# A three-part fp32 kernel on one NeuronCore: its first stage rewritten, with chunks across the sequences, attention output made transposed in 32-row strips, and weights loaded in place

## The chip, the cores and the metric

The kernel runs on one core of one Trainium2 chip, as one program. The metric is the device time in microseconds of that core, from the first to the last instruction; lower is better. TensorE (PE in the rows) multiplies, VectorE (DVE), ScalarE (ACT) and GpSimd (POOL) do the elementwise work, and SyncE (SP) issues most of the transfers between the chip's memory and SBUF. PEld is TensorE's weight load, which runs beside its matmuls.

## What is computed

Three steps follow each other. The first is a linear attention with a decaying state, for 4 sequences of 768 tokens and 8 heads of 48:

```python
batch, n_heads, seq, head_dim = (4, 8, 768, 48)
for t in range(S):
    kt, vt, rt = (k[:, :, t], v[:, :, t], r[:, :, t])
    cur = np.einsum('bhd,bhe->bhde', u[None] * kt, vt)
    y[:, :, t] = np.einsum('bhd,bhde->bhe', rt, state + cur)
    state = w[None, :, :, None] * state + np.einsum('bhd,bhe->bhde', kt, vt)
```

The second takes y as 3072 rows of 384, multiplies by `w_in` (384 x 2048), applies a smooth ramp, and multiplies by `w_out` (2048 x 384):

```python
h = x @ w_in
g = np.where(pos, h, np.where(neg, 0.0, (h + beta) ** 2 / (4.0 * beta)))   # pos: h >= 1, neg: h <= -1
return (g @ w_out).astype(np.float32)
```

The third normalises the rows, scores them against 8 expert vectors, and gives each row to its best expert, two matmuls with a relu between, scaled by the gate's weight. Everything is fp32.

## The kernel before

`build` runs three stages. `stage_ab` is the attention, the ramp's two matmuls and the logits of the experts. `stage_general` is a slow path that a flag (`wide`) switches off for these inputs. `stage_rc` is the experts, and runs the (expert, chunk) pairs that have rows. Only `stage_ab` is rewritten; `stage_rc` changes in the order in which it stores rows.

**Tiles and chunks.** A tile is 128 tokens of one sequence, 24 in all (`NTILE`), 6 in each sequence. A chunk is 4 tiles, 512 tokens, 6 in all (`NC`). Before, the tiles run through sequence 0, then 1, 2 and 3, and a chunk is four tiles that follow each other, so each tile needs the state of the tile ahead of it; `keep` clears the state at a sequence's end.

**The attention of a tile.** VectorE scales r and k by tables of powers of the decay (`scale`, L526 and L529). TensorE turns both (`turn_rk`, 8 transposes, L670), ScalarE copies the results to `rT` and `kT` (L389). TensorE makes the scores of each head (`scores`, L684): even heads lie in rows 0 to 47 and odd heads in rows 64 to 111 of `kT` and `rT`, and the two use different halves of the array's rows. VectorE masks the scores (`causal`, L541). Then TensorE makes the state's update (`update`, L695) and the output (`make_y`): 4 matmuls from the state (L705) and 8 from the masked scores (L708), tokens in the rows and 48 or 96 columns wide. A token's own term is not in the masked scores: GpSimd multiplies r, u and k (L338, L340), VectorE sums (`own_sum`, L535), GpSimd multiplies v by the sum (`own_y`, L347), and VectorE adds it to the output (L557). The finished output of a chunk is turned (`turn_y`, 12 transposes, L718) and split into a high fp32r part (ScalarE, L395) and the rest (VectorE, L562), which makes `x0T`, the second step's operand.

An fp32 matmul stands in the rows as two MATMUL instructions and two LDWEIGHTS. The large matmuls run instead in fp32r on values split in two, three passes per product (`PASSES`).

**The second step of a chunk.** For each of 16 blocks f of 128 hidden columns: 9 matmuls into `h_ps` (L791), the ramp in five elementwise steps that alternate between VectorE and ScalarE (L623, L428, L429, L627, then the split L434, L617), and 9 matmuls into `x_ps` (`down`, L780), two blocks behind. The attention of the next chunk's tile j is laid between these blocks: `turn_rk` after block 4j, `scores` after 4j+1, `update` and `make_y` after 4j+2. `turn_y` stands between `down(13)` and `down(14)`. The logits of the chunk before are made in block 7 (L727, L730) and turned in block 8 (L741); chunk 0 runs them too, on nothing.

**What sets the order.** Each engine's program is written out by hand; counters (`wait`, `raises`) tie them. Chunks 0 to 3 are a loop of two iterations with two chunks in each, chunks 4 and 5 are written out.

**Ahead of chunk 0** the first four tiles are made, in two sets of buffers and banks (`first_tiles`). The weights of the second step come in 10 pieces through `xbuf` (2 buffers); each piece is split by ScalarE (`split_hi`, L383) and by VectorE or GpSimd (`piece_lo`, L257), and only then is the next loaded (`load_piece`).

## Time and profile before

| | |
|---|---|
| median of 3 runs | 862.66 us (858.47 to 866.45) |
| the profiled execution's own span | 865.1 us |
| PE busy | 809.6 us, 94% of the span |
| DVE, ACT, POOL busy | 48%, 35%, 13% |
| chain that ended last | PE 24%, DVE 1%, the rest near 0 (the part that could be followed) |
| waits in the first 560 us, longest in total | POOL for DVE 398.1 us, ACT for DVE 229.7 us, DVE for PE 146.4 us |

The times of the profile are of one execution, and 2.4 us above the median. In the page, a long wait of an engine that is not the bottleneck costs nothing: here the elementwise engines wait for each other and for TensorE, and TensorE waits for little.

### The profile page before, as it was taken

How to read it: one execution, taken by the hardware profiler on the slowest of the kernel's cores; microseconds unless marked ns; L12 is line 12 of the kernel's file. 1: busy time of each engine (PE TensorE's matmuls, PEld its weight loads, DVE VectorE, ACT ScalarE, POOL GpSimd, SP SyncE). 2: the span in 40 equal slices, each digit the busy share in tenths (PEclk: the TensorE clock that was granted, in tenths of full speed). 3: DMA queues.
4: the chain of work that ended last, by engine and by line, in shares of the span. 5: the costliest groups of instructions: out<-in, count | busy, mean ns of one | idle time of the engine just before them, and what ended most of it. 6: DMA issues, size and time to landing. Idle time of an engine off the chain costs nothing. (4 is left out here: it accounts for less than half of the span.)

```text
span 865.1 us, 11994 instructions
## 1 busy us (share of the span) xinstructions
PE 809.6 (94%) x4252; PEld 676.2 (78%) x4253; DVE 416.6 (48%) x703; ACT 299.5 (35%) x487; POOL 112.5 (13%) x121
## 2 busy tenths in 40 slices
PE   3997999999998999999999999999927999999996
PEld 2995878887886878887888868877706999988995
DVE  6565445555455545565456645454434432232231
ACT  2135334443345333453335433453423221121120
POOL 4344111101111111101011110000024000000000
PEclk9998899999999999999999999999967999999998
DMA  5263111111111111111012100000035022022021
GB/s 131 77 177 101 28 28 28 28 47 28 28 28 58 28 28 28 36 53 22 20 28 63 22 9 1 38 1 1 0 112 183 2 73 73 1 74 73 0 73 36
DMA packets 86875, 40.32 MB, mean 47 GB/s; under 512 B 76440, under 2 KB 84256, under 8 KB 86816
## 3 DMA queue, kind: packets, MB, share of 16 engines
q1 hardware_dynamic: 85504, 34.81, 15.6%
q10 hardware_dynamic: 1312, 4.73, 1.4%
q8 instruction: 36, 0.59, 0.3%
q14 instruction: 23, 0.19, 0.1%
HBM read 30.10 MB, written 9.44 MB: 46 GB/s over the span
## 5 line engine op out<-in xcount | busy, mean ns | idle before, releaser
L780 PE MATMUL x_ps<-g_p,wout_p 128*128 128x512 f32 x864 | 220.1, 400 | 0.3 <-DVE g_p L617 0.3
L791 PE MATMUL h_ps<-x0T,win_p 128*128 128x512 f32 x864 | 215.7, 395 | 4.4 <-DVE x0T L562 3.0
L791 PEld LDWEIGHTS h_ps<-x0T,win_p 128*128 128x128 f32 x864 | 162.2, 189 | 39.4 <-issue 5.2
L780 PEld LDWEIGHTS x_ps<-g_p,wout_p 128*128 128x128 f32 x864 | 158.8, 190 | 39.1 <-issue 5.1
L428 ACT ACTIVATE above<-h_ps,minus_one 128x512 f32<-128x512 f32 x96 | 66.0, 687 | 255.2 <-DVE mid L623 250.0
L623 DVE TENSOR_SCALAR mid<-h_ps 128x512 f32<-128x512 f32 x96 | 66.2, 690 | 164.2 <-PE h_ps L791 163.7
L1327 PE MATMUL ch_ps<-x_p,w_p 128*128 128x512 f32 x432 | 108.9, 400 | 11.9 <-DVE w_p L1393 11.9
L1316 PE MATMUL cy_ps<-w_p,h_p 128*128 128x384 f32 x576 | 107.8, 337 | 0.0
L627 DVE TENSOR_TENSOR mid<-mid,above 128x512 f32<-128x512 f32 x96 | 70.3, 732 | 76.3 <-ACT mid L429 76.3
L1316 PEld LDWEIGHTS cy_ps<-w_p,h_p 128*128 128x128 f32 x576 | 102.0, 188 | 4.0 <-issue 0.4
L1327 PEld LDWEIGHTS ch_ps<-x_p,w_p 128*128 128x128 f32 x432 | 82.2, 192 | 28.1 <-issue 12.6
L1405 DVE SCALAR_TENSOR_TENSOR h_p<-ch_ps,h_p 128x512 fp32r<-128x512 f32 x48 | 33.2, 691 | 123.1 <-ACT h_p L1273 123.1
L1273 ACT ACTIVATE h_p<-ch_ps 128x512 fp32r<-128x512 f32 x48 | 28.7, 597 | 157.9 <-PE ch_ps L1327 157.9
L434 ACT ACTIVATE g_p<-mid 128x512 fp32r<-128x512 f32 x96 | 60.7, 632 | 60.4 <-DVE mid L627 59.9
L347 POOL TENSOR_TENSOR y_now<-rkv,q 128x384 f32<-128x384 f32 x24 | 22.4, 932 | 419.0 <-DVE q L535 398.1
L617 DVE TENSOR_TENSOR g_p<-mid,g_p 128x512 fp32r<-128x512 f32 x96 | 67.5, 703 | 2.0 <-ACT g_p L434 1.8
L429 ACT ACTIVATE mid<-mid,half_col 128x512 f32<-128x512 f32 x96 | 68.3, 712 | 0.0
L708 PE MATMUL a_ps<-rkv,sc_m 128*128 128x48 f32 x352 | 46.9, 291 | 0.0
L708 PEld LDWEIGHTS a_ps<-rkv,sc_m 128*128 128x128 f32 x352 | 46.1, 211 | 0.0
L695 PEld LDWEIGHTS a_ps<-rkv,ks 128*128 128x128 f32 x176 | 24.2, 204 | 8.8 <-issue 7.6
L684 PEld LDWEIGHTS a_ps<-rT,kT 48*128 48x128 f32 x352 | 23.0, 200 | 10.0 <-issue 5.5
L338 POOL TENSOR_TENSOR ruk<-rkv,u_rep 128x384 f32<-128x384 f32 x24 | 30.1, 1255 | 4.0 <-DMA rkv<-in_k 4.0
(177 smaller groups left out, 625.1 us busy)
## 6 DMA issues: line engine op xcount, KB each, us to landing
xr<-xT_scratch SPq DMA_DIRECT2D x8, 768.0 KB, 4.7
rkv<-in_r SPq DMA_DIRECT2D x24, 192.0 KB, 2.9
rkv<-in_k SPq DMA_DIRECT2D x24, 192.0 KB, 3.3
rkv<-in_v SPq DMA_DIRECT2D x24, 192.0 KB, 2.7
xT_scratch<-xbuf ACTq DMA_DIRECT2D x6, 768.0 KB, 3.3
out<-acc SPq DMA_DIRECT2D x12, 384.0 KB, 2.5
xbuf<-in_moe_w_in SPq DMA_DIRECT2D x6, 512.0 KB, 4.8
xbuf<-in_moe_w_out SPq DMA_DIRECT2D x4, 768.0 KB, 4.9
```

Source lines behind the costliest of these rows:

```text
L428: raises(act.activation(above[:, f % 2], h_ps[f % 2][:, :], ACT.Relu, bias=minus_one[:, :]), "over")
L429: raises(act.activation(mid[:, f % NM], mid[:, f % NM], ACT.Square, bias=half_col[:, :], scale=0.5), "squared")
L434: raises(act.activation(g_p[:, f % NG, 0], mid[:, f % NM], ACT.Copy), "g_hi")
L617: raises(dve.tensor_tensor(g_p[:, f % NG, 1], mid[:, f % NM], g_p[:, f % NG, 0].bitcast(FP32), ALU.subtract), "g_lo")
L623: raises(dve.tensor_scalar(mid[:, f % NM], h_ps[f % 2][:, :], -1.0, 1.0, ALU.max, ALU.min), "clamped")
L627: raises(dve.tensor_tensor(mid[:, f % NM], mid[:, f % NM], above[:, f % 2], ALU.add), "g_sum")
L708: last = pe.matmul(a.banks[1][:, h * D:(h + 1) * D], a.sc_m[:, h % 2, (h // 2) * P:(h // 2 + 1) * P], v[:, h], start=False, stop=(h == H - ...
L780: last = pe.matmul(x_ps[kk][:, :], wout_p[:, a, at:at + P], g_p[:, f % NG, b], start=(f == 0 and n == 0), stop=(f == NF1 - 1 and n == 2))
L791: last = pe.matmul(h_ps[f % 2][:, :], win_p[:, a, kk * F1 + f * P:kk * F1 + (f + 1) * P], x0T[:, par, b, kk], start=(kk == 0 and n == 0), ...
L1316: last = pe.matmul(y_ps[t][:, 0:HD], h_p[:, f % NH, a, t * P:(t + 1) * P], w2_p[:, b, f], start=(f == 0 and n == 0), stop=(f == NF2 - 1 an ...
L1327: last = pe.matmul(h_ps[f % 2][:, :], w1_p[:, a, kk, f * P:(f + 1) * P], x_p[:, par, b, kk], start=(kk == 0 and n == 0), stop=(kk == KD - ...
L1405: raises(dve.scalar_tensor_tensor(h_p[:, f % NH, 1], h_ps[f % 2][:, :], 0.0, h_p[:, f % NH, 0].bitcast(FP32), ALU.max, ALU.subtract), "h_lo")
```

## The change

**Order of tiles.** The tiles run across the sequences: tile it is position it // 4 of sequence it % 4, a chunk is one tile of each sequence, and each sequence has a state of its own (`state[:, b]`). The first four tiles have no state behind them. The second step's rows come out in another order, and `stage_rc` stores them by it. `keep` is gone.

**Output transposed, in strips.** `make_y` makes the output with the features in the rows: 32 features a matmul, 128 tokens wide, at rows 0, 32, 64 or 96 of the bank. 48 features of a head are a strip of 32 and a half strip of 16; the half strips of two heads share a strip, for which GpSimd copies the rest of v beside zeros (`vz`). Per tile 12 matmuls from the state (none in the first four tiles) and 16 from the scores. `turn_y` is gone; ScalarE and VectorE split the bank directly (`rows_y`, `rows_low`). The rows of `w_in` are permuted to fit, by 24 transfers of 32 rows.

**Own term in the diagonal.** GpSimd writes ident times the own sum over all 128 x 1024 scores (`own_diagonal`), VectorE copies the scores above it by a mask with COPY_PREDICATED (`causal`). `own_y` and the sum L557 are gone.

**Weights in place.** Four quarters of each matrix land where their low part will stand; the low part is written over them. All are issued by SP behind the first tiles' r, k and v, and wait for nothing. The splits of the later quarters stand in blocks 1 to 5 of chunk 0.

**Loops written out**; chunk 0 has no logits of a chunk before it; the small steps on the expert vectors stand later.

The core of the diff:

```diff
-                def make_y(it, par, a):
-
-                    v = rkv[:, par, 2]
-                    wait(pe, "stated", it - 1)
-                    for pr in range(NPAIR):
-                        cols = slice(pr * 2 * D, (pr + 1) * 2 * D)
-                        pe.matmul(a.banks[1][:, cols], a.rT[:, pr * P:(pr + 1) * P], state[:, cols],
-                                  start=(pr == 0), stop=False, skip_group_check=True)
-                    for h in range(H):
-                        last = pe.matmul(a.banks[1][:, h * D:(h + 1) * D], a.sc_m[:, h % 2, (h // 2) * P:(h // 2 + 1) * P],
-                                         v[:, h], start=False, stop=(h == H - 1), skip_group_check=True)
+                def make_y(it, a):
+
+                    n, b = it // B, it % B
+                    v, rest = rkv[:, b, 2], vz[:, it % 2]
+                    y = a.banks[1]
+
+                    def strip(kk, s):
+                        return y[s * HALF:(s + 1) * HALF, kk * P:(kk + 1) * P]
+
+                    wait(pe, "vz_done", it)
+                    if n:
+                        wait(pe, "stated", it - B)
+                        st = state[:, b].rearrange("p (q s e) -> p q s e", q=NPAIR, s=3)
+                        for kk in range(2):
+                            for s in range(4):
+                                h = 4 * kk + s
+                                pe.matmul(strip(kk, s), st[:, h // 2, h % 2 * 2], a.rT[:, (h // 2) * P:(h // 2 + 1) * P],
+                                          start=(kk == 0), stop=False, skip_group_check=True)
...
+                    for kk in range(2):
+                        for s in range(4):
+                            h = 4 * kk + s
+                            pe.matmul(strip(kk, s), v[:, h, h % 2 * REST:h % 2 * REST + HALF], a.sc_m[:, h, :],
+                                      start=(n == 0 and kk == 0), stop=False, skip_group_check=True)
...
-                def turn_y(c):
...
+                def own_diagonal(it, a, lag):
 
                     wait(pool, "q_ready", it)
-                    v_here(pool, it, par)
-                    wait(pool, "y_out", it - 1)
-                    raises(pool.tensor_tensor(y_now[:, :, :], rkv[:, par, 2],
...
+                    wait(pool, "y_done", it - lag)
+                    raises(pool.tensor_tensor(a.sc_m[:, :, :],
+                                              ident[:, :].rearrange("p (o t) -> p o t", o=1).broadcast_to([P, H, P]),
+                                              q[:, it % 2].rearrange("p (h o) -> p h o", o=1).broadcast_to([P, H, P]),
+                                              ALU.mult), "diag_done")
...
+                        raises(dve.copy_predicated(a.sc_m[:, odd::2, :], mask[:, :, :].bitcast(INT32),
+                                                   a.banks[odd][:, :].rearrange("p (h t) -> p h t", h=NPAIR)), "masked")
...
+                            sp.dma_start(win_raw[s * HALF:(s + 1) * HALF, some, kk, :],
+                                         w_strips[pr, strip][:, some, :]).then_inc(win_loaded[i], 16)
```

How the instructions move. First TensorE in chunk 0, from block 2's attention to the next `down`; `a_ps` are the attention's banks. Before:

```order
L695 MATMUL a_ps<-rkv,ks 128x96 x4
L705 MATMUL a_ps<-state,rT 128x96 x4
L708 MATMUL a_ps<-rkv,sc_m 128x48 x8
L224 ISA
L780 MATMUL x_ps<-g_p,wout_p 128x512 x9
```

and now:

```order
L692 MATMUL a_ps<-rkv,ks 128x96 x4
L712 MATMUL a_ps<-rT,state 32x128 x8
L715 MATMUL a_ps<-rT,state 32x128 x4
L720 MATMUL a_ps<-sc_m,rkv 32x128 x8
L725 MATMUL a_ps<-sc_m,vz 32x128 x8
L792 MATMUL x_ps<-g_p,wout_hi 128x512 x2
```

Twelve matmuls of 128 rows became 28 of 32 rows, in the same place, and each is wider.

Second, TensorE ahead of chunk 0, from the first scores on; set a is `rs`, `rT` and `a_ps`, set b is now `rs_b` and `h_ps` (before `mid`, `xbuf` and `h_ps`). Before:

```order
L684 MATMUL a_ps<-rT,kT 128x128 x8
L757 MATMUL l_ps<-ident,mid 128x8 x3
L758 MATMUL l_ps<-in_range,ones 1x3
L695 MATMUL a_ps<-rkv,ks 128x96 x4
L684 MATMUL h_ps<-xbuf 128x128 x8
L705 MATMUL a_ps<-state,rT 128x96 x4
L708 MATMUL a_ps<-rkv,sc_m 128x48 x8
L670 MATMUL x_ps<-ident,rs 128x128 x4
```

and now:

```order
L682 MATMUL a_ps<-rT,kT 128x128 x8
L682 MATMUL h_ps<-rT_b,kT_b 128x128 x8
L692 MATMUL a_ps<-rkv,ks 128x96 x4
L720 MATMUL a_ps<-sc_m,rkv 32x128 x8
L725 MATMUL a_ps<-sc_m,vz 32x128 x8
L670 MATMUL x_ps<-ident,rs 128x128 x4
L670 MATMUL x_ps<-ident,ks 128x128 x4
L692 MATMUL h_ps<-rkv,ks_b 128x96 x4
```

The scores of two tiles now stand together, the state's matmuls are gone, and the turn of the expert vectors (L757) has moved into chunk 0.

Third, VectorE between the last split of x0 and its first clamp of chunk 0 (L623 before, L630 now); `x0T` is the second step's operand. Before:

```order
L562 TENSOR_TENSOR x0T<-a_ps,x0T 128x512 x2
L562 TENSOR_TENSOR x0T<-l_ps,x0T 128x512
L231 UNCONDITIONAL_BRANCH
L231 ISA
L623 TENSOR_SCALAR mid<-h_ps 128x512
```

and now (`L94` to `L499` are the small steps on the expert vectors, of which the first and last rows stand here):

```order
L548 TENSOR_TENSOR x0T<-h_ps,x0T 128x3x128
L94 TENSOR_SCALAR e_root<-e_root 8x1
...
L499 TENSOR_SCALAR mid<-mid,e_inv,tau_e 8x384
L511 TENSOR_TENSOR rs<-rkv,tab_r 128x8x48
L515 TENSOR_TENSOR ks<-rkv,tab_k 128x8x48
L520 TENSOR_REDUCE q<-ruk 128x8
L244 TENSOR_TENSOR wout_lo<-wout_raw,wout_hi 128x1536
L630 TENSOR_SCALAR mid<-h_ps 128x512
```

Fourteen instructions now stand between x0 and the first clamp, where there was none.

## Rows read from the trace of the kernel before

**Rows 1.** Windows by stage: PE, PEld, DVE, ACT, POOL busy (x instructions), PEclk, DMA, GB/s

```profile
68.20:172.40 104.20, 101.15 (x537) 82.68 (x538) 55.05 (x87) 41.40 (x66) 19.59 (x15) 0.93 0.17 36
269.20:365.50 96.30, 94.73 (x536) 77.38 (x537) 52.58 (x87) 38.38 (x64) 12.45 (x12) 1.00 0.15 34
556.20:632.00 75.80, 75.50 (x313) 55.54 (x311) 33.80 (x52) 36.36 (x59) 0.00 (x0) 1.00 0.05 21
632.00:865.00 233.00, 204.81 (x1015) 184.03 (x1014) 75.21 (x130) 47.67 (x80) 15.03 (x20) 0.94 0.18 62
```

**Rows 2.** Timeline of PE, chunk 1: start us, us, engine, line, operation

```profile
219.42 0.60 PE L670 MATMUL a_ps<-ident,rs 128*128 128x128 f32 x4
219.86 0.60 PE L670 MATMUL a_ps<-ident,ks 128*128 128x128 f32 x4
...
225.06 1.16 PE L684 MATMUL a_ps<-rT,kT 48*128 48x128 f32 x16
...
231.23 1.06 PE L705 MATMUL a_ps<-state,rT 128*128 128x96 f32 x8
232.12 1.91 PE L708 MATMUL a_ps<-rkv,sc_m 128*128 128x48 f32 x16
233.85 2.32 PE L780 MATMUL x_ps<-g_p,wout_p 128*128 128x512 f32 x9
```

**Rows 3.** Timeline of all engines where chunk 3 follows chunk 2

```profile
360.09 1.03 PE L718 MATMUL a_ps<-ident,y_sb 128*128 128x128 f32 x8
...
361.31 4.38 PE L780 MATMUL x_ps<-g_p,wout_p 128*128 128x512 f32 x18
...
361.84 0.68 DVE L617 TENSOR_TENSOR g_p<-mid,g_p 128x512 fp32r<-128x512 f32 x1
...
362.45 0.54 DVE L535 TENSOR_REDUCE q<-ruk 128x8 f32<-128x384 f32 x1
...
365.53 2.21 PE L791 MATMUL h_ps<-x0T,win_p 128*128 128x512 f32 x9
```

**Rows 4.** Timeline of PE, chunk 0, blocks 7 and 8

```profile
116.38 2.74 PE L727 MATMUL l_ps<-xbuf,en_t 128*9 128x512 f32 x6
118.96 1.02 PE L730 MATMUL l_ps<-xbuf,norm_col 128*9 128x512 f32 x2
119.91 2.34 PE L780 MATMUL x_ps<-g_p,wout_p 128*128 128x512 f32 x9
```

**Rows 5.** Timeline ahead of chunk 0: one tile's matmuls

```profile
15.48 1.12 PE L670 MATMUL x_ps<-ident,rs 128*128 128x128 f32 x4 [1.24 <-DVE ks L529]
...
20.10 2.08 PE L684 MATMUL a_ps<-rT,kT 48*128 48x128 f32 x16
...
23.75 1.99 PE L695 MATMUL a_ps<-rkv,ks 128*128 128x96 f32 x8 [1.03 <-DVE sc_m L541]
...
29.49 3.54 PE L708 MATMUL a_ps<-rkv,sc_m 128*128 128x48 f32 x16
```

**Rows 6.** Timeline: VectorE's small steps on the expert vectors, first and last

```profile
16.74 0.13 DVE L109 TENSOR_SCALAR e_root<-e_root 8x1 f32<-8x1 f32 x1
...
20.07 0.47 DVE L511 TENSOR_SCALAR mid<-mid,e_inv,tau_e 8x384 f32<-8x384 f32 x1
```

**Rows 7.** Timeline of PE at the start of chunk 0

```profile
68.25 3.70 PE L791 MATMUL h_ps<-x0T,win_p 128*128 128x512 f32 x9 [3.01 <-DVE x0T L562]
...
81.54 0.66 PE L695 MATMUL a_ps<-rkv,ks 128*128 128x96 f32 x4 [2.74 <-DVE sc_m L541]
```

**Rows 8.** Groups of instructions by shape: busy us, mean ns, idle before

```profile
L541 DVE TENSOR_TENSOR sc_m<-a_ps,mask 128x512 f32<-128x512 f32 x44 | 28.2, 681 | 0.3 <-PE a_ps L684 0.3
...
L257 DVE TENSOR_TENSOR wout_p<-xbuf,wout_p 128x1536 fp32r<-128x1536 f32 x2 | 4.0, 2066 | 0.0
```

**Rows 9.** The same, POOL

```profile
L257 POOL TENSOR_TENSOR win_p<-xbuf,win_p 128x1024 fp32r<-128x1024 f32 x3 | 7.0, 2348 | 6.1 <-ACT win_p L383 6.1
```

**Rows 10.** Window of the first loads (columns as in rows 1)

```profile
8.00:10.00 2.00, 0.00 (x0) 0.00 (x0) 1.86 (x5) 0.00 (x0) 1.44 (x2) 1.00 1.05 317
```

778 lines of the change are left out of this document (406 added, 372 removed).

## Prediction

> **What bounds the kernel now.** I read the windows by stage first. From 68.2 us on, four of the six chunks take about 96 us, of which TensorE is busy 94.7; chunk 0 takes 104.2 and chunk 5, which has no attention beside it, 75.8; the experts take the last 233 [rows 1]. VectorE is busy in 52.6 of 96.3 us. So from 68 to 632 us the time is what TensorE issues, and a microsecond taken from its list is a microsecond of the kernel. Ahead of 68.2 it is otherwise: TensorE issues the attention of four tiles, one behind the other, at about twice the duration that the same instructions have later: 16 instructions of L708 take 3.54 us there and 1.91 in chunk 1 [rows 2, 5]. The profile's granted clock doesn't show it there, the durations do: they are those of 1.2 GHz beside 2.4. The experts are not touched: the pairs that run are those with rows, and I expect none more or fewer.
>
> **Part 1, the output in strips.** Before, a tile's output is 24 instructions from 231.23 to 233.85, 2.62 us, or 0.11 each, whether 96 or 48 columns wide [rows 2]: the weight load of 128 columns sets the pace. Now it is 28 matmuls, 56 instructions, each with 32 weight columns and 128 moving ones. No row has a 32-column instruction. The bounds: if strips don't overlap, each costs what a transposition of 128 columns costs, four from 219.42 to 219.86, 0.11 us [rows 2]; 56 make 6.2 us. If the four strips of a group run together, 14 steps of 0.11 make 1.54. Nearest is L684, whose even and odd heads use different halves of the array: 16 instructions, each 128 columns wide, in 1.16 us, where 16 apart would be 1.75 [rows 2]. That is 8 steps of 0.11 and 0.28 for entering, leaving and the last one's tail. So halves of rows do overlap, though both passes of one matmul stand ahead of the other half's in the program. I take the same for the four strips of columns, with 0.2 for entering and leaving: 1.54 + 0.2 = 1.74, or 0.88 less a tile; I use 0.85. Twenty tiles stand beside the second step, so 17 us.
>
> The Trainium skill (TensorE: Matmul & The Clock Gate, Part 3) gives 2.38x for three column tiles, measured, and says that a weight load overlaps a running matmul only where the row group differs. The strips of one column group all share the row group. By the first figure the sum stays as it is; if the second rule also holds for strips, the time is rival B's. No row here has a column strip. TensorEngine Tiling (Array Packing), Key Properties, has the engine drain when the mode changes; the 0.28 of L684 agrees with a cost of that sort.
>
> **Part 2, the turn of y.** It takes 360.09 to 361.31, 1.22 us [rows 3], five times. But it is also cover: `down(15)` needs the low part of block 15. VectorE's order now puts own_sum (0.54) ahead of that low part, which ran 361.84 to 362.52 [rows 3]; now it would end at about 363.1. `down(13)` ends at 360.1 and `down(14)`, half of the 4.2 us up to 365.53, at 362.2, so TensorE waits some 0.9 us. Of 1.22 only 0.3 is gained a chunk, 1.5 in all.
>
> **Part 3, logits of nothing.** Chunk 0 loses L727 and L730, 116.38 to 119.91, 3.5 us, and with the turn of block 8 about 3.9 [rows 4]. On TensorE's path, all gained.
>
> **Part 4, the start.** TensorE's chain of transposes starts at 15.48 [rows 5]; I put it at 13.5, since the tables no longer wait behind the squares of the expert vectors. Per tile at that clock: turns 2 x 1.06 = 2.1, scores 2.1, update 1.9 [rows 5], output without the state's part: 32 instructions, 8 steps of 0.21, 1.7. Four tiles: 4 x 7.8 = 31.2. Before, a tile cost 2.1 + 2.1 + 1.9 + 2.0 + 3.5 = 11.6. To this come waits. GpSimd's diagonal is 1024 elements a row; the subtraction of the same size takes 2.35 us [rows 9]. Lower bound 1.7 (no reading of two full operands), upper 3.5 beside VectorE. For tiles 0 and 1 it stands behind own_sum, and the masks wait for it, 2 to 3 us together. The mask by COPY_PREDICATED has no row; I take that of L541, 0.68 a piece [rows 8], lower bound 0.4, upper 1.2. h of block 0 then starts at about 13.5 + 31.2 + 2.8 = 47.5, against 68.25 [rows 7].
>
> VectorE isn't free then: the ten small steps, 16.74 to 20.54, 3.8 us [rows 6], scaling and own_sum of tile 4, 1.6, and a low part of 1536 columns, 2.07 [rows 8], put its first clamp at about 54.9; before, it was where h ended, 68.25 + 3.70 = 71.95 [rows 7]. So the chunk begins in earnest 17 us earlier. In it, chunk 0's 8 us above its neighbours [rows 1] are a wait of 2.74 [rows 7] and stretches at the half clock. I put them down to GpSimd's low parts beside VectorE, 2.35 us and more each [rows 9]; now five splits stand in blocks 1 to 5 instead, on ScalarE, VectorE and GpSimd. VectorE has some 40 of 96 us free [rows 1] and TensorE two blocks of slack, so I give back 3 of the 8. The start is worth 20 us.
>
> **What hides the rest.** The rank of transfers: 12 of r, k, v (2.4 MB) and 6.3 MB of weights without any wait. In the first loads the queue moved 317 GB/s at a full share of its engines [rows 10]; 8.7 MB are 28 us at that rate, 44 at 200 GB/s. Tile 4's r and k, which VectorE needs at about 51, stand behind them all on SP. So the cover is 5 to 20 us. GpSimd's diagonal in a later tile has two blocks (8 us) until the mask needs it. The mask itself stands on the path only at the first blocks of a chunk, where there is no `down` to cover it: at 1.2 us a piece it would cost 1 us a chunk, 5 in all. `rows_low` and `next_state` have a `down` and an h (4.2 us) as cover.
>
> **Sum.** 20 (start) + 17 (strips) + 1.5 (turn of y) + 3.9 (logits) = 42.4. From the profiled 865.1 this leaves 822.7; the median runs are 2.4 below, so 820.
>
> **Rivals.** A, my forecast, four strips together: 820, between 804 (masks and waits cheaper, no half clock in chunk 0: start 28, and 0.3 more a tile) and 836 (COPY_PREDICATED dear, diagonal 3.5 us, half clock again). Chance 0.73.
>
> B, the slower one: strips run one after the other, for instance because a strip's weight load waits for the strip ahead. A tile is then 6.2 + 0.2 instead of 2.62, 3.8 more where I have 0.85 less: 20 x 4.65 = 93 worse than A, and 4 x 5.1 = 20 at the start's clock: about 930. It decides from 43 us of loss on: with 20 tiles and the start, from about 3.6 us a tile. For it: no row with a column strip, and three or four moving operands of all 128 rows at once that halves of rows don't need. Against it: L684. Chance 0.14, by L684 against the rest.
>
> C, strips overlap by twos, as in-order issue of two passes each would give: 28 steps of 0.11, 3.3 us a tile, 1.5 more than A twenty times and 1.7 four times: 857. Against it: L684's passes don't keep to program order, or its 8 pairs wouldn't fit in 1.16. Chance 0.08.
>
> D, the strips as in A, but the transfers are late: 8.7 MB at 130 GB/s, under half of [rows 10], as 24 transfers of 32 rows and the small pieces of r, k and v might give, end at 69, VectorE's scaling of tile 4 waits, and the start gains nothing: 840 to 845. Chance 0.05.
>
> **Numbers.** The range takes A and C, from 804 to 858; outside are B, and A's edge below. A measurement of this kernel tells about 1% from no change, so faster is below 854, slower above 871. A and D are faster (0.73 + 0.05), C is split, 0.03 faster and 0.05 same; B is slower, with 0.01 for mishaps not priced here.
>
> **What would show it.** In the profile after: the strips' 56 instructions from the first L712 to `down` in 1.7 us (6.4 under B, 3.3 under C), first starts some ns apart; the first h at 47 to 48 and the first clamp near 55; chunks 1 to 4 at 92 to 93 us; a wait of about 1 us ahead of `down(15)`; chunk 5 and the experts as before. I am wrong if chunks 1 to 4 are above 96, if the first h is later than 55, or if SP's transfer of tile 4's r lands behind 51.

## The result, and the profile after

The changed kernel takes 818.68 us (median of 4 runs, 818.09 to 820.48), the kernel before 861.99 us: 0.9508 of it, with a 95% interval of 0.9452 to 0.9564. The forecast was 820. The profiled execution has a span of 816.3 us, 48.8 less than that of the profiled execution before, where 42.4 were forecast. The median moved by 43.3: the profiled span of before lies 3.1 above its median, that of after 2.4 below its own. So the two profiled executions lie 5.5 us further apart than the medians, the one at the slow end of its spread and the other at the fast end of its own. Against the medians the sum of 42.4 is off by 0.9 us and the time is right within 0.2%; against the two traces the sum is 6.4 too small. The rest of this document takes the steps apart by these two traces, so up to 5.5 us of what it finds beyond the forecast may be the pick of executions and not the change.

The windows by stage of the kernel after, with the columns of [rows 1]. The first is the start, then chunks 0, 1 and 4, chunk 5 with the last logits, and the experts:

```profile
0.00:43.20 43.20, 25.03 (x261) 20.55 (x262) 27.97 (x61) 11.81 (x19) 23.56 (x43) 0.88 0.96 211
43.20:140.10 96.90, 88.75 (x645) 71.71 (x646) 74.66 (x100) 46.10 (x69) 39.24 (x29) 0.98 0.29 52
140.10:231.80 91.70, 90.17 (x654) 71.38 (x653) 54.26 (x84) 39.47 (x67) 19.32 (x21) 1.00 0.16 35
...
415.10:506.20 91.10, 90.19 (x654) 71.36 (x653) 52.13 (x81) 39.48 (x67) 13.42 (x15) 1.00 0.02 10
506.20:583.00 76.80, 75.72 (x315) 55.61 (x313) 34.49 (x53) 36.35 (x59) 0.00 (x0) 1.00 0.05 21
583.00:816.00 233.00, 204.98 (x1014) 184.22 (x1014) 74.47 (x129) 47.73 (x80) 15.09 (x20) 0.94 0.18 62
```

TensorE is still the bound from chunk 1 on: 90.2 of 91.7 us. It issues more instructions a chunk than before (654 against 536 in [rows 1]) in less time. In chunk 0 it is busy for 88.8 of 96.9, so 8 us of waits stand there, and in the start it is busy for 25 of 43.

| stretch | before | after | gain |
|---|---|---|---|
| to the first block of chunk 0 | 68.25 | 43.20 | 25.0 |
| chunk 0 | 104.2 | 96.9 | 7.3 |
| chunk 1 | 96.8 | 91.7 | 5.1 |
| chunk 2 | 96.3 | 91.6 | 4.7 |
| chunks 3 and 4 together | 190.7 | 182.8 | 7.9 |
| chunk 5, to its last h | 61.9 | 61.9 | 0 |
| from there to the end | 247.0 | 248.2 | -1.2 |

The times are those of the first matmul of each chunk's block 0 in the two traces. The gains sum to 48.8.

The strips themselves, in the timeline of TensorE in chunk 1 (start us, us, engine, line, operation):

```profile
149.45 1.10 PE L692 MATMUL a_ps<-rkv,ks 128*128 128x96 f32 x8 [0.60 <-DVE sc_m L527]
150.48 0.65 PE L712 MATMUL a_ps<-rT,state 128*32 128x128 f32 x16
150.94 0.40 PE L715 MATMUL a_ps<-rT,state 128*32 128x128 f32 x8
151.16 0.62 PE L720 MATMUL a_ps<-sc_m,rkv 128*32 128x128 f32 x16
151.59 0.62 PE L725 MATMUL a_ps<-sc_m,vz 128*32 128x128 f32 x16
```

These are the 56 instructions of one tile's output: from 150.48 to the first `down` behind them they take 1.66 us, against 2.62 for 24 instructions in [rows 2].

The chunk's end, TensorE and VectorE, to be read beside [rows 3]:

```profile
136.74 0.55 DVE L520 TENSOR_REDUCE q<-ruk 128x8 f32<-128x384 f32 x1
...
137.20 0.68 DVE L621 TENSOR_TENSOR g_p<-mid,g_p 128x512 fp32r<-128x512 f32 x1
...
137.94 0.73 PE L792 MATMUL x_ps<-g_p,wout_hi 128*128 128x512 f32 x2 [0.76 <-DVE g_p L621]
```

VectorE makes the sum of own terms, then the low part of block 15, and TensorE waits 0.76 us for that, as forecast (0.9).

And what the forecast did not have: two waits of TensorE in chunk 0, and VectorE and GpSimd at the second of them.

```profile
45.80 1.00 POOL L318 TENSOR_TENSOR ruk<-rkv,u_rep 128x384 f32<-128x384 f32 x1 [10.85 <-DMA rkv<-in_k]
45.82 1.40 DVE L511 TENSOR_TENSOR rs<-rkv,tab_r 128x384 f32<-128x384 f32 x1 [0.61 <-DMA rkv<-in_k]
...
47.14 1.34 DVE L515 TENSOR_TENSOR ks<-rkv,tab_k 128x384 f32<-128x384 f32 x1
...
48.54 0.66 PE L670 MATMUL a_ps<-ident,rs 128*128 128x128 f32 x4 [3.00 <-DVE ks L515]
...
64.32 3.50 POOL L244 TENSOR_TENSOR wout_lo<-wout_raw,wout_hi 128x1536 fp32r<-128x1536 f32 x1 [11.95 <-ACT wout_hi L379]
...
64.36 3.87 DVE L542 TENSOR_TENSOR state<-sum_t,w_step 128x384 f32<-128x384 f32 x1
...
72.40 0.66 PE L670 MATMUL a_ps<-ident,rs 128*128 128x128 f32 x4 [3.20 <-DVE ks L515]
```

The first wait (3.0 us) is for tile 4's scaled k: its r and k landed only at 45.8, five microseconds ahead of the 51 at which the forecast needed them, but the chunk was there earlier than forecast. VectorE itself waited only 0.61 us for them. Its two scalings then took 1.40 and 1.34 us, where the same two take 0.56 and 0.55 in a run below whose data come earlier: GpSimd's product starts on the same data at the same moment. The second (3.2 us) ends behind an addition of VectorE of 384 columns that takes 3.87 us. In the run without GpSimd's low parts, below, it takes 0.56. It starts 0.04 us behind GpSimd's low part and ends 0.4 us behind it.

### The profile page after: what moved, and what is told of

It reads as the page before. It is cut to its first block and busy times, and to the rows that moved or that the text cites. A ratio compares the mean times of both kernels' runs of the same rounds, so it can differ in the third digit from the quotient of the medians.

```text
span 816.3 us, 12482 instructions
## 1 busy us (share of the span) xinstructions
PE 755.1 (92%) x4840; PEld 617.5 (76%) x4841; DVE 426.5 (52%) x676; ACT 299.8 (37%) x489; POOL 149.2 (18%) x166
## 5 line engine op out<-in xcount | busy, mean ns | idle before, releaser
L792 PE MATMUL x_ps<-g_p,wout_hi 128*128 128x512 f32 x576 | 184.7, 402 | 3.5 <-DVE g_p L621 3.2
L806 PE MATMUL h_ps<-x0T,win_hi 128*128 128x512 f32 x576 | 180.3, 394 | 1.2 <-DVE x0T L548 1.2
L630 DVE TENSOR_SCALAR mid<-h_ps 128x512 f32<-128x512 f32 x96 | 66.2, 689 | 131.7 <-PE h_ps L806 131.5
L792 PEld LDWEIGHTS x_ps<-g_p,wout_hi 128*128 128x128 f32 x576 | 103.4, 188 | 35.3 <-issue 8.1
L806 PEld LDWEIGHTS h_ps<-x0T,win_hi 128*128 128x128 f32 x576 | 107.5, 189 | 24.0 <-DVE x0T L548 1.5
L806 PE MATMUL h_ps<-x0T,win_lo 128*128 128x512 f32 x288 | 113.0, 392 | 0.0
L792 PE MATMUL x_ps<-g_p,wout_lo 128*128 128x512 f32 x288 | 112.6, 391 | 0.0
L334 POOL TENSOR_TENSOR sc_m<-ident,q 128x1024 f32<-128x1024 f32 x22 | 46.2, 2102 | 306.9 <-DVE q L520 306.9
L621 DVE TENSOR_TENSOR g_p<-mid,g_p 128x512 fp32r<-128x512 f32 x96 | 81.5, 849 | 1.7 <-ACT g_p L438 1.4
L806 PEld LDWEIGHTS h_ps<-x0T,win_lo 128*128 128x128 f32 x288 | 54.4, 189 | 11.5
L792 PEld LDWEIGHTS x_ps<-g_p,wout_lo 128*128 128x128 f32 x288 | 54.1, 188 | 11.8
L318 POOL TENSOR_TENSOR ruk<-rkv,u_rep 128x384 f32<-128x384 f32 x24 | 29.1, 1214 | 16.6 <-DMA rkv<-in_k 10.9
## 6 DMA issues: line engine op xcount, KB each, us to landing
wout_raw<-in_moe_w_out SPq DMA_DIRECT2D x4, 768.0 KB, 13.3
```

Of the source, the lines that this page charges most:

```text
L334: raises(pool.tensor_tensor(a.sc_m[:, :, :], ident[:, :].rearrange("p (o t) -> p o t", o=1).broadcast_to([P, H, P]), q[:, it % 2].rearrang ...
L621: raises(dve.tensor_tensor(g_p[:, f % NG, 1], mid[:, f % NM], g_p[:, f % NG, 0].bitcast(FP32), ALU.subtract), "g_lo")
L630: raises(dve.tensor_scalar(mid[:, f % NM], h_ps[f % 2][:, :], -1.0, 1.0, ALU.max, ALU.min), "clamped")
L792: last = pe.matmul(x_ps[kk][:, :], (wout_hi, wout_lo)[a][:, f, cols], g_p[:, f % NG, b], start=(f == 0 and n == 0), stop=(f == NF1 - 1 and ...
L806: last = pe.matmul(h_ps[f % 2][:, :], (win_hi, win_lo)[a][:, f // QF, kk, cols], x0T[:, c % 2, b, kk], start=(kk == 0 and n == 0), stop=(k ...
```

## The experiments

Times of TensorE's waits are those of one profiled execution for each run; medians are of 4 runs or more. The first runs of changed kernels are compared with the 818.68 us above, the later ones with a second run of the changed kernel.

### The strips: in turn, and all in one place

`make_y` walks round the four strips inside each group of products. Here the strip is the outer loop:

```diff
-                        for kk in range(2):
-                            for s in range(4):
-                                h = 4 * kk + s
-                                pe.matmul(strip(kk, s), st[...], a.rT[...], ...)
+                    for s in range(4):
+                        if n:
+                            for kk in range(2):
+                                h = 4 * kk + s
+                                pe.matmul(strip(kk, s), st[...], a.rT[...], ...)
...
```

> The changed kernel, but the 56 instructions of an output tile are issued strip by strip (14 in a row to one strip of 32 columns of the array, then the next strip) and no longer round the four strips. Same work. Theory (instructions overlap only with neighbours that write another strip): the tile's output goes from 1.66 us to nearly the price of one strip at a time, 56 x 0.11 = about 6.2 us, so +4.5 us on each of 20 tiles = +90 us, about 910 us. Rival (the array looks further ahead, or what made the step cheap is only the short 32-column weight load and not the overlap): the tile's output stays within 0.3 us of 1.66, time 815 to 825 us.

Measured: 882.58 us (882.27 to 882.98), 63.9 above the changed kernel. Neither number was right. Chunk 1, in its windows:

```profile
151.90:256.90 105.00, 103.47 (x653) 84.73 (x652) 53.92 (x84) 39.82 (x67) 19.20 (x21) 1.00 0.14 31
```

That is 13.3 us more a chunk, 3.3 a tile: the output takes 5.0 us instead of 1.7. The timeline shows why it is neither 1.7 nor 6.2:

```profile
162.27 0.62 PE L713 MATMUL a_ps<-rT,state 128*32 128x128 f32 x4
...
163.38 0.27 PE L723 MATMUL a_ps<-sc_m,vz 128*32 128x128 f32 x1
163.39 0.30 PE L713 MATMUL a_ps<-rT,state 128*32 128x128 f32 x1
163.49 0.27 PE L723 MATMUL a_ps<-sc_m,vz 128*32 128x128 f32 x1
163.52 0.27 PE L713 MATMUL a_ps<-rT,state 128*32 128x128 f32 x1
...
164.51 0.30 PE L713 MATMUL a_ps<-rT,state 128*32 128x128 f32 x1
```

L723 is the end of a strip, L713 the beginning of the next, and their instructions alternate: the next strip starts when four of this one are still to come. A strip begins every 1.12 us, where 14 instructions at 0.11 would be 1.54. So TensorE does take the next strip's work ahead, but only some four instructions ahead. Going round the strips, an instruction for another strip always stands within two of the last, and all four keep going; with 14 in a row it mostly doesn't. The run also answers a rival: inside a strip the eight instructions of L713 and L719 take 0.11 us each though they write different columns of the bank by pairs, so it is the strip that they share, and not the place in the bank, that keeps them apart.

In the second run all strips write rows 0 to 31:

```diff
-                        return y[s * HALF:(s + 1) * HALF, kk * P:(kk + 1) * P]
+                        return y[0:HALF, kk * P:(kk + 1) * P]
```

> The changed kernel, but all 56 instructions of an output tile write the same 32 rows, so all use the same 32 columns of the array (this leaves three quarters of the attention's output unwritten; the amount of work is the same). Theory (the four strips run together, and this is most of what makes the new form cheap): one at a time at 0.11 us each is 6.2 us per tile against 1.66, +4.5 us x 20 tiles in the chunks, and +2 to 5 us in the start: 908 to 930 us. Rival (an instruction of 32 output rows is cheap by itself, 1.66/56 = 0.03 us, whatever its columns): no change, 815 to 825 us. If this and the run with the strips one after the other agree within 1%, the overlap is only between neighbours.

The run as a whole took 2357.17 us and says nothing: rows that were never written send tokens to more experts, and the experts' stage has 3456 matmuls of one form where it had 432. The first stage can be read alone, since its work does not depend on the values. Chunk 1's window and one tile in it:

```profile
156.40:266.30 109.90, 108.38 (x653) 89.62 (x652) 53.94 (x84) 39.79 (x67) 19.20 (x21) 1.00 0.13 29
```

```profile
166.74 1.94 PE L712 MATMUL a_ps<-rT,state 128*32 128x128 f32 x16
168.51 1.04 PE L715 MATMUL a_ps<-rT,state 128*32 128x128 f32 x8
169.38 1.91 PE L720 MATMUL a_ps<-sc_m,rkv 128*32 128x128 f32 x16
171.13 1.91 PE L725 MATMUL a_ps<-sc_m,vz 128*32 128x128 f32 x16
172.97 0.74 PE L792 MATMUL x_ps<-g_p,wout_hi 128*128 128x512 f32 x2
```

From 166.74 to 172.97 are 6.23 us for 56 instructions, 0.111 each, as expected to the hundredth. The chunk is 18.2 us longer, 4.55 a tile. The last h of chunk 5 starts at 657.5 instead of 568.1, 89.4 later, against the expectation's 90 for the chunks with 2 to 5 more for the start, and against rival B's 93 with 20 more for the start. The start gives only 3.4 of it (first block at 46.63), and chunk 0 another 12.9. So 32 output columns by themselves save nothing: the price of one instruction stays 0.11 us, and all of the gain is in the overlap of the four strips.

### The loop, written out in the kernel before

```diff
-            with eng.Fori(0, NC // 2 - 1) as m:
-                for par in range(2):
-                    body(m * 2 + par, par, True, False)
+            for m in range(NC // 2 - 1):
+                for par in range(2):
+                    body(m * 2 + par, par, True, False)
```

> The kernel before, with its loop over pairs of chunks written out (the only edit); the attention and the weights are as before. Theory (part of the unforecast gain is the loop's back edge, 1.4 us of idle TensorE at 267.8 us and 1.2 us in the first blocks of chunk 2, which the changed kernel does not have since it has no loop): 2.0 to 3.0 us faster than before, 0.9965 to 0.9977 of it. Rival (the back edge is hidden, and these idle stretches come from the queue of TensorE or from transfers and stay): within 0.5 us of before, and the idle at about 267.8 stays.

Measured: 862.15 us (856.14 to 864.35, 12 runs) against 859.66 (857.01 to 866.67, 17 runs), ratio 1.0005 with an interval of 0.9973 to 1.0037. The expected 0.9965 to 0.9977 and no change both touch that interval, so the times decide nothing: single runs of the kernel before spread over 9.7 us. The traces do. Where chunk 2 follows chunk 1, in the kernel before:

```profile
269.22 2.33 PE L791 MATMUL h_ps<-x0T,win_p 128*128 128x512 f32 x9 [1.38 <-issue]
...
275.77 1.16 PE L684 MATMUL a_ps<-rT,kT 48*128 48x128 f32 x16 [1.27 <-ACT kT L389]
```

and with the loop written out:

```profile
267.61 2.21 PE L791 MATMUL h_ps<-x0T,win_p 128*128 128x512 f32 x9
...
272.91 1.16 PE L684 MATMUL a_ps<-rT,kT 48*128 48x128 f32 x16
```

Both waits are gone. Chunks 1 and 2 take 95.3 us each, where they took 96.8 and 96.3, together 2.5 us less. That is the gain of the changed kernel in chunks 1 and 2 that strips and turn don't account for. It is shown by one trace of each; that it shortens the median is not.

### The logits of nothing, taken from the kernel before

On top of the loop written out, the blocks of chunk 0 that make the logits of a chunk that does not exist are left out:

```diff
-                        if f == L_SLOT:
+                        if c and f == L_SLOT:
                             make_logits(c - 1, 1 - par)
```

> The kernel before with its loop written out, and without the logits that it makes in chunk 0 for a chunk that does not exist (10 instructions of TensorE, and what VectorE and ScalarE do for them). Theory (the change's term of 3.9 us for this is right, and the block where they stand is bound by TensorE): chunk 0 is 3.5 to 4.3 us shorter than with the loop written out alone (where it is 104.0 us from its first block to chunk 1's), so about 99.9 us. Rival (the clock's half level and the wait for the masks in that chunk swallow it): less than 2 us shorter.

Chunk 0 in its windows, without the logits and, second, of the run before this with them:

```profile
66.10:161.10 95.00, 92.78 (x525) 78.46 (x526) 53.97 (x83) 40.30 (x63) 20.01 (x14) 0.97 0.18 39
```

```profile
68.30:172.30 104.00, 101.15 (x537) 82.57 (x538) 55.15 (x87) 41.62 (x66) 19.54 (x14) 0.93 0.17 36
```

It is 9.0 us shorter, not 3.5 to 4.3. The granted clock of the chunk is 0.97 where it was 0.93. With the logits, TensorE is at 1.2 GHz, by the granted clock, from 68.7 to 72.1 and from 82.4 to 92.6 us; without them, to 71.3 us and then no more in this chunk. The second stretch lies ahead of block 7, where the logits stand, and TensorE's own list is the same up to there. What its clock did there is known, why is not: the starts of the two executions had their lower levels at other places too. By half of 8.4 us at the lower level the clock is worth 4.2 of the 9.0, the wait for the first masks 0.6, and the rest, 4.2, fits the 3.9 of the logits.

The median nevertheless is 861.44 us, 1.0019 of the kernel before (0.998 to 1.0057). In the trace, 9.0 us are gained in chunk 0 and 2.2 ahead of it, where nothing was edited, and 7.6 are lost later, in front of the first matmul of the experts:

```profile
637.19 7.77 POOL L1234 MEMSET acc<- 128x9216 f32 x1
```

```profile
637.20 0.35 DVE L1396 TENSOR_REDUCE den<-diff 128x24 f32<-128x192 f32 x1 [0.43 <-ACT diff L1257]
637.59 7.41 DVE L1397 TENSOR_SCALAR den<-den 128x24 f32<-128x24 f32 x1
```

An operation of 24 columns takes 7.41 us. GpSimd's clearing of `acc` started 0.4 us ahead of it, and both end at 645.0. With the loop alone written out, the same operation takes 0.22 us: the clearing starts at 648.94, behind the last of these steps. Nothing in that stage was edited; only the two engines' arrival there moved against each other. It looks the same as VectorE's 3.87 us in the changed kernel, but no run edits it.

### The start without pairs

TensorE takes the first four tiles one behind the other:

```diff
-                turn_rk(0, set_a, first_turn[0], True)
-                turn_rk(1, set_b, first_turn[1], True)
-                scores(0, set_a, True)
-                scores(1, set_b, True)
...
+                for b, (a, banks) in enumerate(((set_a, first_turn[0]), (set_b, first_turn[1])) * 2):
+                    turn_rk(b, a, banks, True)
+                    scores(b, a, True)
+                    update(b, a)
+                    make_y(b, a)
```

> The changed kernel, but in the start TensorE takes the first four tiles one after the other (turn, scores, update, output, then the next tile) where the change works them in pairs with two sets of buffers; the other engines keep their order. Theory (the pairs are what hides each tile's chain of turn, copy, scores, masks, update): each tile waits for ScalarE's two copies and VectorE's two masks, about 9.5 us a tile instead of 7.5, first block of chunk 0 at 50 to 53 us where it is at 43.2, time 825 to 829 us. Rival (the start is bound by VectorE's own queue, whose results end every wait of TensorE there, so TensorE's order matters little): first block at most 3 us later, time 817 to 822 us.

Measured: 829.62 us (829.18 to 829.88), 10.9 above the changed kernel. The first block of chunk 0 is at 56.7 us, 13.5 later, and so later than the theory's 50 to 53, and the time is just above its 825 to 829; chunk 0 makes up 1.3 of it. The window of the start:

```profile
0.00:56.70 56.70, 31.82 (x262) 25.41 (x263) 28.89 (x61) 11.68 (x19) 27.15 (x47) 0.79 0.91 196
```

Of the 13.5 us, 6.8 are TensorE's busy time: 31.8 us for the same instructions that take 25.0 in the changed kernel. The granted clock of the start is 0.79 against 0.88: it is 0.5 for 17.1 us, from 29.5 on, and again from 50 us to the first block, where the changed kernel has 10.2 us in all. The column shows 1.00 ahead of the first of these stretches in either kernel, though the durations are those of 1.2 GHz there too: four transposes take 1.06 us in the changed kernel from 12.4 to 16.0, and here they and what follows have such durations from 13.2 to about 26. The other 6.7 are waits, now for masks and for copies, up to 3.5 us each. The theory had only the waits. What it missed is that TensorE also ran the tiles slower; that the waits between them are why is not shown.

### The changed kernel again, and three waits taken away one by one

> The changed kernel once more, unedited, on the chip that runs the next three, so that these are compared with it and not with a run on another chip. Expected: 817 to 821 us, TensorE's waits at the same places (3.0 us ahead of tile 4's turn, 3.2 us ahead of tile 5's, 0.76 us ahead of the last down block of chunks 0 to 3).

Measured: 819.19 us (818.86 to 819.80). The waits are where they were: 2.45 us ahead of tile 4's turn, 3.20 ahead of tile 5's, 0.76 four times ahead of `down(15)`. One thing differs: the first block of chunk 0 is at 44.9, not 43.2, with 13.6 us of the start at 1.2 GHz where the other execution had 10.2. The same kernel, then, moves by 1.7 us in its start. The kernel before, whose start nobody edited, has its first block at 68.25, 68.28 and 66.12 us in three traces.

**The low part of block 15** goes ahead of `scale_k` and the sum (in chunks 4 and 5 it stays):

```diff
                             scale_r(it + 1, set_a, 1)
+                            if f == NF1 - 1:
+                                g_low(f)
                             scale_k(it + 1, set_a, 1)
                             own_sum(it + 1)
```

> The changed kernel, but VectorE makes the low part of block 15 between the two scalings of the next tile, ahead of the sum of its own terms, and no longer after it. Theory (the 0.76 us that TensorE waits ahead of down(15) at the end of chunks 0 to 3 is VectorE's queue, and this is what was left of the turn's 2.6 us): the four waits go, 4 x 0.76 = 3.0 us less than the changed kernel. Rival (the wait moves: the low part comes 1.5 us earlier, but the scaled k and the sum of the next tile come 0.85 us later, so the turn of the next tile or its masks wait): the sum of TensorE's idle time in chunks 0 to 3 stays within 0.5 us, time within 0.5 us of the changed kernel.

Measured: 816.76 us (816.41 to 817.54), 2.4 less than the changed kernel. Chunk 1's window:

```profile
141.20:232.20 91.00, 90.11 (x653) 71.35 (x652) 54.39 (x84) 39.37 (x67) 18.83 (x21) 1.00 0.16 36
```

The 0.76 us are gone from all four chunk ends, and a chunk is 0.65 us shorter. The theory holds, and almost all of the 3.0 us arrives.

**Tile 4's transfers** are issued ahead of the last three quarters of `w_out`:

```diff
+                load_rk(B)
+                load_v(B)
                 for i in range(1, NQ):
                     load_wout(i)
-                for it in range(B, NTILE):
+                for it in range(B + 1, NTILE):
```

> The changed kernel, but tile 4's r, k and v are issued ahead of the last three quarters of w_out. Theory (TensorE's 3.0 us ahead of tile 4's turn is half transfer, half VectorE's queue: the data landed at about 45.8 us, VectorE is free of the embedding's rows at 45.2 us, so once the data is early the scaling starts 0.6 us earlier): the wait falls from 3.0 to 2.4 us, time 0 to 1 us less. Rival (the transfer alone holds it: forecast D in small): the wait falls below 1 us, time 2 to 3 us less. Third way (w_out's quarters come late instead): a new wait of TensorE ahead of down(4) or down(8) of chunk 0, of 2 us or more.

Measured: 815.85 us (815.20 to 817.80), 3.3 less. GpSimd, which needs the same data, starts on it at 39.98 instead of 45.80, and the wait of TensorE is 0.78 us. No wait ahead of `down(4)` or `down(8)` appears. So the rival's forecast holds: with the data early, the wait is nearly gone. But its mechanism had a second part. VectorE waited 0.6 us for the data in the first trace of the changed kernel; its two scalings take 0.56 and 0.55 us here, where they took 1.40 and 1.34 beside GpSimd's product. Of the 2.2 us by which TensorE's wait shrank against that trace, 0.6 are the transfer's lateness and 1.6 the collision that it brought about. Of the 3.3 us, chunk 0 has 1.3 (95.7 us against 97.0) and the start 1.5 (first block at 43.4), which the edit does not explain and which lies within what the start moves by itself.

**GpSimd makes no low parts**; VectorE makes them in blocks 6, 8 and 10:

```diff
-                    if it < B + 2:
-                        wout_low(pool, 2 + it - B)
-                    elif it == B + 2:
-                        win_low(pool, 3)
...
+                        if c == 0 and f in (6, 10):
+                            wout_low(dve, 2 + (f > 6))
+                        if c == 0 and f == 8:
+                            win_low(dve, 3)
```

> The changed kernel, but GpSimd makes no low parts of the weights (3 instructions of 2.3 to 3.5 us); VectorE makes them in blocks 6, 8 and 10 of chunk 0. Theory (TensorE's 3.2 us ahead of tile 5's turn at 69.2 us is VectorE's new state, 3.87 us instead of about 0.6 because GpSimd's low part ran beside it): VectorE's new state of tile 4 takes under 1 us, the wait of 3.2 us goes, time 2.5 to 3.2 us less. Rival (the duration is VectorE's own and comes from something else, or the added 3 low parts of about 1.7 us on VectorE delay blocks 6 to 10 by as much): the sum of TensorE's waits in chunk 0 stays within 1 us.

Measured: 815.26 us (814.75 to 817.26), 3.9 less. VectorE's addition:

```profile
65.55 0.56 DVE L538 TENSOR_TENSOR state<-sum_t,w_step 128x384 f32<-128x384 f32 x1
```

It takes 0.56 us, and the wait of 3.2 us ahead of tile 5's turn is gone: the theory holds. But the gain in chunk 0 is only 0.7 us (96.3 against 97.0): its first block came at 42.0, 2.9 us earlier than in the second run of the changed kernel, and the wait for tile 4's data, which lands when it lands, grew from 2.45 to 4.72 us. The cause of the wait is shown; the sum of 3.9 us is largely the start's own movement, 2.9 in the trace.

### All together

The fourth edit, new here, puts the ten small steps on the expert vectors behind tile 4's scaling:

```diff
-                emb_rows()
                 scale_r(B, set_a, 2)
                 scale_k(B, set_a, 2)
                 own_sum(B)
+                emb_rows()
```

> The changed kernel with four edits at once: VectorE's low part of block 15 ahead of the sum of own terms, tile 4's transfers ahead of the last three quarters of w_out, GpSimd without low parts, and (new) VectorE's rows of the embedding (10 small steps, 2.1 us) behind the scaling of tile 4 and no longer ahead of it. Theory (the three waits found are apart from each other, so their gains of 2.4, 3.3 and 3.9 us add, and with the data early the scaling follows the last rows at once, 2.1 us earlier): 819.2 - 2.4 - 3.3 - 3.9 = 809.6 us, with up to 1.0 us more for the order of the rows, 808.5 to 810.5 us. Rival (part of the last two gains was the phase of TensorE's clock in the start, since the first block came 1.5 to 2.9 us earlier in their traces for no wait that the edit touches): 811 to 814 us.

Measured: 811.67 us (809.71 to 813.90). The gain is 7.5 us and not 9.6: the median is in the rival's range. The profiled execution is the fastest of the four. In it, the windows of the start and of chunk 0:

```profile
0.00:42.10 42.10, 24.74 (x262) 20.47 (x263) 28.39 (x61) 11.97 (x19) 26.16 (x47) 0.88 0.91 188
42.10:134.90 92.80, 88.65 (x645) 71.86 (x646) 72.30 (x104) 46.16 (x69) 24.06 (x21) 0.98 0.31 64
```

Chunk 0 is 4.2 us shorter than in the changed kernel's second run, and the chunks 1 to 3 are 0.6 shorter each. That is what the edits touch, 6.0 us; the start, 2.8 us earlier, was again at its better place. By the traces two of the three runs had been credited with a start that happened to be early, by 1.5 and by 2.9 us (that of the run with block 15's low part was at 44.9, like the changed kernel's), and it was counted twice in the sum. That this is the 2.1 us missing from the median fits, but is not shown. A new wait of 1.8 us also appears in chunk 0, for the expert vectors that the fourth edit put later.

**The start's order** is changed on GpSimd, and in the same way VectorE scales tile 2 ahead of its sum and squares the expert vectors later:

```diff
                 own_diagonal(0, set_a, 2)
-                rest_of_v(1)
-                own_weight(2)
                 own_diagonal(1, set_b, 2)
+                rest_of_v(1)
+                own_weight(2)
```

> As the kernel with four edits, and the start's order changed on two engines: GpSimd makes tile 1's diagonal right behind tile 0's, ahead of the product for tile 2; VectorE scales tile 2 right behind tile 1's masks, ahead of its sum, and squares the embedding after tile 3's sum. Theory (the start is bound by VectorE's and GpSimd's queues and not by transfers or TensorE): tile 2's turn starts at 22 to 23 us where it is at 25, the first block of chunk 0 at 39 to 41 us, 2 to 3 us less than the four edits alone. Rival (the clock or VectorE's 4.6 us for the step's table, beside GpSimd, holds tiles 2 and 3 anyway): first block within 1 us of the four edits alone, same time within 1 us.

Measured: 812.65 us (810.89 to 813.99), no gain, as the rival has it. Tile 2's turn does start at 22.98, as expected, but tile 3's waits 5.51 us where it waited 1.39, and the first block is at 43.3:

```profile
24.69 4.72 DVE L590 TENSOR_SCALAR w_step<-ones,wcol 64x48 f32<-64x48 f32 x8 [1.30 <-POOL wcol L356]
...
30.86 0.55 DVE L513 TENSOR_TENSOR ks_b<-rkv,tab_k 128x384 f32<-128x384 f32 x1
```

Eight small operations of VectorE, 4.72 us together beside GpSimd, stand ahead of tile 3's scaling. What was gained for tile 2 is waited for at tile 3. The last run removes that:

```diff
+                scale_r(3, set_b, 2)
+                scale_k(3, set_b, 2)
                 dve.wait_ge(stepped, 7)
                 for odd in range(2):
                     rows = slice(DP * odd, DP * odd + DP)
-                    for pr in range(NPAIR):
-                        last = dve.tensor_scalar(w_step[rows, pr, ...], ones[rows, 0:D], wcol[rows, pr:pr + 1], None, ALU.mult)
+                    last = dve.tensor_tensor(w_step[rows, :, ...], ones[...].broadcast_to(...), wcol[...].broadcast_to(...), ALU.mult)
```

> As the kernel with the start's order changed, and two edits more on VectorE: tile 3 is scaled ahead of the table of decay steps and no longer behind the first state, and that table is made by 2 instructions with broadcast inputs and no longer by 8 of 0.59 us. Theory (TensorE's 5.5 us ahead of tile 3's turn at 26.0 us is VectorE's 4.7 us table and two small steps in its queue): tile 3's turn starts at about 26 us where it is at 31.5, the first block of chunk 0 at 38 to 40 us where it is at 43.3, time 808 to 810.5 us (812.65 without the two edits). Rival (the scores of tile 2, which wait for tile 0's state, take over the wait, and tile 4's r and k, which land at 39.6 us, hold chunk 0's blocks as before): first block 1 to 2 us earlier, and time within 1 us of 812.

```profile
25.32 0.76 DVE L591 TENSOR_TENSOR w_step<-ones,wcol 64x192 f32<-64x192 f32 x2
```

```profile
42.64 1.89 POOL L336 TENSOR_TENSOR sc_m<-ident,q 128x1024 f32<-128x1024 f32 x1 [0.32 <-DVE q L518]
...
42.83 1.72 DVE L96 TENSOR_TENSOR e_inv<-e_inv,e_ss 8x1 f32<-8x1 f32 x1
...
46.23 0.35 PE L782 MATMUL l_ps<-ident,mid 8*128 8x8 f32 x3 [3.69 <-DVE mid L497]
```

Measured: 810.33 us (808.82 to 810.91, 5 runs), 0.9431 of the kernel before (0.9413 to 0.9449). The table takes 0.76 us instead of 4.72, tile 3's turn starts at 25.75 and the first block of chunk 0 at 39.3, as the theory has it. The time lies in its range too, but of 4.0 us at the first block 2.3 are left: TensorE now waits 3.69 us for the expert vectors, where it waited 1.8 with the four edits; one of their steps, one number in each of 8 rows, takes 1.72 us beside GpSimd's diagonal, in this run and in the one before it. The median is 8.9 us below the changed kernel's second run and the lowest of all. But the runs with four edits and this one were made on different chips, and beside the kernel before, run on the same chip each time, they stand alike: 0.9427 (0.9364 to 0.9489) and 0.9431. So the step from 811.67 to 810.33 us is not told apart from none. What is gained over the changed kernel is in the start, in chunk 0 and at the chunk ends.

## Why the prediction was right, step by step

**Strips, 0.85 us a tile: right.** The block that holds update and output went from 7.68 to 6.91 us, and chunks 1 and 2 from 95.3 with the loop written out to 91.7 and 91.6, which is 0.84 a tile when the turn's 0.3 is taken off. The sum of 14 steps of 0.11 and 0.2 gave 1.74, the trace has 1.7. The reading from L684 was sound: the two halves of rows were the same effect with two parts. That strips overlap, and not that they are narrow, is shown by the run with all strips in one place, at 6.2 us a tile where rival B had 6.4. Rival B was priced right for the chunks, 4.55 us a tile against 4.65, and too dear in the start, 3.4 us against 20: there too an instruction took 0.11 us and not the 0.21 of the lower clock, and part of the longer output filled waits. By the last h that makes 89.4 us, so about 908 us and not 930. Rival C, by twos, at 3.3 us a tile, doesn't fit the 1.7. The order round the strips is needed: with one strip after the other, 64 us are lost.

The rule of the Trainium skill (TensorE: Matmul & The Clock Gate, Part 3) that a weight load overlaps a running matmul only where the row group differs does not hold for these strips: the four of a group share all rows, and 56 instructions fit in 1.7 us. By that rule the time would have been rival B's, 930 as forecast and about 908 by the run in one place.

**The turn of y, 0.3 a chunk: right.** The wait that takes its place, forecast at 0.9, is 0.76, and is where it was expected. The run that moves the low part takes it away and gains 2.4 us. What the turn's end is worth by itself, 1.5 in all, no run takes apart.

**Logits of nothing, 3.9: right by the difference of the traces, but not told apart in time.** Chunk 0 gains 7.3 us, which is 3.9 and four tiles at 0.85, but only because larger terms cancel there (below). In its own experiment the edit came with 4.2 us of clock and lost 7.6 elsewhere.

**The start, 20: the step that failed, by 4.7 in these two traces.** It was forecast from the first clamp, at 54.9; it is at 50.5. Behind that clamp chunk 0 gives 3.3 beyond strips and logits, where 3 were forecast. So the start is worth 21.4 + 3.3 = 24.7. Part of the 4.7 can be the pick of executions: the first block of before was also seen 2.1 us earlier, and that of after 1.7 us later. Behind it are terms that were mis-sized:

- TensorE's clock. The forecast gave all four tiles the price at 1.2 GHz, 31.2 us, because the rows of before have it so from the first turn to the last. After, TensorE works 22.5 us between its first turn and block 0: a tile's output, 32 instructions, takes 1.1 us for tiles 0 and 3 (at 2.4 GHz) and 1.9 for tiles 1 and 2. I took a level of the clock for a property of the start. With the tiles in pairs the granted clock of the start is 0.88, with one at a time 0.79; in the kernel before the column reads 1.00 throughout the start, against the durations, so it can't be set beside these.
- The waits. I had 2.8 us in the start. There are 8.3: 2.1 for the first masks, 2.8 for tile 2's scaling, 2.2 for tile 3's behind the table of steps, 1.2 for the last rows. This error of 5.5 has the other sign and hides most of the 8.7 of the first. With the first turn 1.1 us earlier than put, the sum is the 4.3 by which block 0 starts ahead of its forecast.
- The ten small steps took 2.1 us and not 3.8, since the price was read from a stretch in which GpSimd worked beside them; the scaling of tile 4 took 2.7 us and not 1.1, beside GpSimd's product, and waited 0.6 for its data. The two cancel: from block 0 to the first clamp are 7.3 us, as forecast (7.4).

The 3 us given back in chunk 0 came out as 3.3, and that is luck. The forecast put the chunk's 8 us down to GpSimd's low parts beside VectorE. For its wait of 2.74 us a row of before that the forecast doesn't have fits that:

```profile
74.38 3.15 DVE L627 TENSOR_TENSOR mid<-mid,above 128x512 f32<-128x512 f32 x1 [1.70 <-ACT mid L429]
```

The same operation takes 0.69 us at 79.50; here GpSimd makes two low parts from 70.09 to 76.99. But the larger part was the clock: 13.6 us of that chunk have a granted clock of 0.5, worth half, 6.8 us, and after only 3.4 us have. Behind the first clamp the clock gave back 3.7 us and the shorter wait for masks 1.9 (0.8 for 2.7), and the new wait behind GpSimd took 3.2. That makes 2.4 of the 3.3, by terms that the forecast didn't have.

Which part of the change made the start short is shown only in pieces: the pairs are worth 13.5 us of it in their own run, the overlap of the strips 3.4. The state that is no longer waited for, the weights in place and the own term in the diagonal were not taken away one by one.

The single prices were good: a piece of COPY_PREDICATED 0.67 us (forecast 0.68), GpSimd's diagonal 2.10 in the mean (2.35).

**Transfers hidden: right in the sum, wrong at one place.** The transfers ran from 2.3 us, where SP issued the first, to 45.8, where tile 4's r and k had landed: 43.5 us, at the far end of the forecast's 28 to 44. "Needed at 51" was worked out from the forecast's own late start; once the start was 4 us better, the same transfer was late, and cost up to 3 us of TensorE's time, of which 0.6 was waiting for it and most of the rest the collision with GpSimd. That is rival D, in small.

**What no step had.** The loop's back edge: the diff replaces a loop by code written out, which I read as a matter of form. In the traces it is worth 2.5 us in chunks 1 and 2. Then GpSimd holding up VectorE, 3.2 us lost. And 1.2 us lost between the last h and the end; in the runs of changed kernels with edits this stretch is 246.9 to 247.7 us long though nothing in it is edited, so most of that is within what it moves by itself.

The total in the profile is 48.8: 24.7 for the start, 17 for strips, 3.9 for logits, 2.5 for the loop, 1.5 for the turn, less 1.2 at the end. This makes 48.4, with 0.4 left open. The medians moved by 43.3, so 5.5 of the 48.8 belong to the two executions; which term they sit in is not known.

## What to carry to other kernels

Small matmuls that leave output rows unused can share the array by strips of 32 output rows, but only if neighbours in the program belong to different strips: go round the strips, don't finish one after the other. Before a transfer is called hidden, compute when it is needed from the best case of the change, not from the likely one. And where VectorE and GpSimd both work, look in the trace for short VectorE operations with long durations that end together with one of GpSimd: such a stall comes and goes as the two engines drift, and can hit an operation that no edit touched.

## What the runs showed of the hardware

**TensorE takes a few instructions ahead, across strips.** With strips in turn, a strip begins every 1.12 us instead of the 1.54 of 14 instructions at 0.11, and the first four instructions of one alternate with the last four of the other. Going round them, 56 instructions take 1.66 us, 0.03 each; on one strip 6.23, 0.11 each.

**GpSimd can block VectorE for the whole length of its operation.** Three cases, of which the first was tested by taking GpSimd's operation away: an addition of 384 columns, 3.87 us beside a low part of 3.50; an operation of 24 columns, 7.41 us beside a clearing of 7.77; one of a single column, 1.72 us beside a diagonal of 1.89. In each VectorE's operation started 0.04 to 0.40 us later than GpSimd's and ended at most 0.4 us behind it. The Trainium skill (SBUF — State Buffer, Who interferes with whom) states this: an operation of VectorE in a mode with both ports, and one with two inputs in SBUF while GpSimd reads SBUF, shares a pair of ports with GpSimd, and the second to issue waits until the first has finished. The addition and the single column have two inputs in SBUF and agree. The operation of 24 columns has one, so it agrees only if it ran in a mode with both ports, which no row shows. What was not blocked agrees too: the reduction L1396, which started 0.01 us behind the clearing, took its 0.35.

**The table of decay steps.** Eight operations of 48 columns take 4.60 us beside GpSimd in the changed kernel and 4.72 in its reordered start, and two of 192 columns 0.76 together, of which only the last 0.3 us ran beside GpSimd's next product. In the kernel before, where GpSimd was idle, the eight took 1.44 us. So how much of the 4 us came from fewer instructions, and how much from not meeting GpSimd, is not told apart.

**The start moves by itself.** Two executions of the same kernel have their first block of chunk 0 at 43.2 and 44.9 us, with 10.2 and 13.6 us of it at a granted clock of 0.5. An edit there that is worth less than 2 us needs several executions to be seen.
